# Chunk rows transposed by DMA from SBUF to SBUF, and one transposing transfer per tile

**Profiler page.** How to read it: one execution, slowest core, us unless ns; L and a number is a source line. 1 busy time by engine, 2 the same in 40 slices (tenths; PEclk the granted TensorE clock), 3 DMA queues, 4 the chain that set the end, 5 groups by cost and what they waited for, 6 DMA issues and landing times.

```text
span 1175.9 us, 35174 instructions
## 1 busy us (share of the span) xinstructions
PE 1086.0 (92%) x11426; PEld 934.4 (79%) x11426; DVE 857.4 (73%) x1757; ACT 661.3 (56%) x1211; POOL 685.8 (58%) x494
## 2 busy tenths in 40 slices
PE   4666789999999999999999999999999999999995
PEld 2322478888888889889898888888888989889885
DVE  5899699696978969698796978969697643333331
ACT  6864446657574565646556465564755545455442
POOL 1035448486675857668585775848668575343343
PEclk9787899999999999999999999999999999999998
DMA  9998345554565544554564555655553575443422
GB/s 293 291 324 237 105 75 115 67 114 84 87 114 72 127 72 80 119 77 122 67 129 72 86 112 81 118 70 100 98 84 63 74 154 68 65 60 50 51 26 24
DMA packets 213457, 124.24 MB, mean 106 GB/s; under 512 B 144663, under 2 KB 205615, under 8 KB 211630
## 3 DMA queue, kind: packets, MB, share of 16 engines
q0 software_dynamic: 45024, 46.59, 27.2%
q1 hardware_dynamic: 168270, 75.39, 27.1%
HBM read 38.85 MB, written 59.63 MB: 84 GB/s over the span
## 4 chain that ended last, share of the span: by engine, by line
PE 65%; DVE 20%; ACT 9%; issue 3%; DMA 1%; DVEq 0%; POOL 0%; ACTq 0%; SPq 0%; PEldq 0%; POOLq 0%
PE psum L1139 11%; PE psum L1142 10%; PE psum L1141 10%; PE psum L1107 7%; PE psum L1110 7%; PE psum L1109 7%; PE psum L1108 7%; DVE hidden L905 5%; PE psum L1122 4%; DVE prod L669 4%; ACT junk L475 3%; PE psum L1045 2%; ACT hidden L511 1%; PE psum L1066 1%; ACT yT L492 1%
## 5 line engine op out<-in xcount | busy, mean ns | idle before, releaser
L406 POOL DMA_INDIRECT out_rows<-late,xg x238 | 399.5, 1679 | 332.1 <-ACT late L533 168.2
L905 DVE SCALAR_TENSOR_TENSOR hidden<-psum,hidden 128x512 f16<-128x512 f32 x476 | 313.9, 686 | 252.4 <-ACT hidden L511 249.7
L1139 PE MATMUL psum<-w2s,hidden 128*128 x1904 | 469.3, 246 | 0.8 <-DVE hidden L905 0.7
L1141 PE MATMUL psum<-w2s,hidden 128*128 x1904 | 468.4, 246 | 0.0
L1142 PE MATMUL psum<-w2s,hidden 128*128 x1904 | 468.3, 246 | 0.0
L511 ACT ACTIVATE hidden<-psum 128x512 f16<-128x512 f32 x476 | 270.7, 595 | 332.7 <-PE psum L1122 201.0
L1107 PE MATMUL psum<-st,w1s 128*128 128x256 f16 x832 | 226.9, 273 | 0.7
L1110 PE MATMUL psum<-st,w1s 128*128 128x256 f16 x832 | 226.8, 273 | 0.0
L1108 PE MATMUL psum<-st,w1s 128*128 128x256 f16 x832 | 226.8, 273 | 0.0
L1109 PE MATMUL psum<-st,w1s 128*128 128x256 f16 x832 | 226.8, 273 | 0.0
L1139 PEld LDWEIGHTS psum<-w2s,hidden 128*128 128x128 f16 x1904 | 185.9, 98 | 26.0 <-issue 21.1
(11 more groups left out here) (182 smaller groups left out, 1308.1 us busy)
## 6 DMA issues: line engine op xcount, KB each, us to landing
xb<-in_x SPq DMA_DIRECT2D x12, 1344.0 KB
out_rows<-zeros SPq DMA_DIRECT2D x19, 576.0 KB
st<-sorted_rows SPq DMA_TRANSPOSE x312
st<-in_moe_w SPq DMA_DIRECT2D x5, 768.0 KB, 9.5
out_rows<-late,xg POOLq DMA_INDIRECT x238
wb<-in_weight_gen SPq DMA_DIRECT2D x14, 224.0 KB
w2s<-in_moe_w SPq DMA_DIRECT2D x3, 768.0 KB, 13.5
xg<-sorted_rows SPq DMA_DIRECT2D x119, 10.0 KB, 2.0
```

The source lines that it names most:

```text
L406: pool.indirect_dma_start(out=out, out_offset=bass.IndirectOffsetOnAxis(ap=xg[:, t % XB, s, E:E + 1].bitcast(I32), axis=0), in_=yo[t % NB] ...
L905: v.scalar_tensor_tensor(hl[:, hq, :].rearrange("p j t -> p (j t)"), psH[q][:, :], 0.0, hh[:, hq, :].rearrange("p j t -> p (j t)"), ALU.ma ...
L1139: nc.tensor.matmul(o, hh[:, j, hs], hi, start=(j == 0 and first), stop=False, skip_group_check=True)
L1141: nc.tensor.matmul(o, hh[:, j, hs], lo, start=False, stop=False, skip_group_check=True)
```

**Old kernel.**

| what | value |
|---|---|
| median of 3 runs | 1177.98 us (1177.76 to 1179.09) |
| the profiled execution's own time | 1177.79 us |
| its span | 1175.9 us |
| granted TensorE clock, mean | 0.976 |
| TensorE matmul busy | 1086.0 us (92%) |
| VectorE, ScalarE, GpSimd busy | 857.4 (73%), 661.3 (56%), 685.8 (58%) us |
| chain that ended last | TensorE 65%, VectorE 20%, ScalarE 9%, issue 3%, DMA 1% |
| first up-pair matmul (L1122) in the chain | 550.92, then 587.84, 595.97, 604.07, 612.17, 620.71 us |
| landing of a tile's gates, xg, after its issue | 2.0 us |

**Task.**

```python
B, S, D, H, K = 4, 3584, 192, 8, 7
N, E, F = 14336, 8, 1024

w = exp(weight_gen - max(weight_gen, axis=-1)); w = w / (sum(w, axis=-1) + 1e-9)
x_pad = concatenate([zeros((B, K - 1, D)), x], axis=1)
out = einsum("bshk,bskhg->bshg", w, x_pad[:, idx].reshape(B, S, K, H, D // H))
x = out.reshape(B * S, D)

logits = x @ w_gate
noise_scale = log1p(exp(x @ w_noise))
noisy_logits = logits + noise_scale * noise
top2 = argpartition(-noisy_logits, 2, axis=1)[:, :2]
top2_w = exp(top2_l - max(top2_l)); top2_w /= sum(top2_w) + 1e-9
for e in range(E):
    for k in range(2):
        mask = top2[:, k] == e
        h = maximum(x[mask] @ w1[e], 0.0)
        out[mask] += top2_w[mask, k, None] * (h @ w2[e])
```

**Patch.** From the fourth chunk on, TensorE's 24 transposes of a chunk and ScalarE's four copies are gone. SyncE issues eight transposing transfers, one per 128 rows of three blocks, from the rows in SBUF to `yTs` in SBUF, once the rows are written and the last chunk's logits are done, ahead of the waits for tile `sure(n - 1)`. The logits move from slots 27 to 30 to slots 28 to 31 and wait for the transfers. A tile's rows come in one transposing transfer in place of three. ScalarE makes the upper copies in the first slot of a tile in place of the second. `yT` is four buffers instead of two; for the room, `junk` and `zeros` lie in other tensors. VectorE no longer waits for the copies before it writes the tap weights to the PSUM bank that the transposes used.

```diff
-AT_HIGH, AT_LOW, AT_SHIFT, AT_TR, AT_EXPW, AT_SQUARES, AT_NORM = 23, 24, 25, 26, 27, 29, 31
+AT_HIGH, AT_LOW, AT_SHIFT, AT_EXPW, AT_SQUARES, AT_NORM = 23, 24, 25, 27, 29, 31
+AT_LOGITS = (28, 29, 30, 31)
...
-        yT = [sb(f"yT{i}", [P, 2 * 3 * P], F16) for i in range(2)]
+        yTs = sb("yT", [P, C * 3 * P], F16)
+        yT = [yTs[:, g * 6 * P:(g + 1) * 6 * P] for g in range(C // 2)]
...
-                for b in range(3):
-                    sp.dma_start(xT[t % XB][:, b, :], xs[bass.ds(r, T), b * P // 2:(b + 1) * P // 2].bitcast(F16),
-                                 transpose=True).then_inc(x_tile[t % XB], 16)
+                sp.dma_start(xT[t % XB][:, :, :], xs[bass.ds(r, T), 0:D].bitcast(F16), transpose=True
+                             ).then_inc(x_tile[t % XB], 16)
...
+            def transpose_rows(n):
+
+                sp.wait_ge(rows_ready, n * 4 + 1)
+                sp.wait_ge(logits_done, n)
+                for c in range(C):
+                    sp.dma_start(yTs[:, c * 3 * P:(c + 1) * 3 * P].rearrange("p (b t) -> p b t", b=3),
+                                 rows[n][:, c, 0:D].bitcast(F16), transpose=True).then_inc(yT_loaded[c // 2], 16)
...
                 for n in range(2, CHUNKS + 1):
+                    if t == sure(n - 1) and ALONE <= n < CHUNKS:
+                        transpose_rows(n)
                     if t == sure(n - 1):
...
-                    if AT_TR <= slot < AT_TR + C // 2:
-                        copy_group(n, slot - AT_TR)
...
-                    if q == 1 and t + 1 < TILES:
+                    if q == 0 and t + 1 < TILES:
                         upper_operands(t + 1)
...
-                if n > ALONE:
-                    dve.wait_ge(yT_ready, n * (C // 2))
...
-            def logits(n, g, depth):
-                pe.wait_ge(yT_ready, n * (C // 2) + g + 1)
+            def logits(n, g, depth=C // 2):
+                if n < ALONE:
+                    pe.wait_ge(yT_ready, n * (C // 2) + g + 1)
+                else:
+                    pe.wait_ge(yT_loaded[g], (n - ALONE + 1) * 2 * 16)
...
-                if n < CHUNKS and AT_TR <= slot <= AT_TR + C // 2:
-                    route_group(n, slot - AT_TR)
+                if n < CHUNKS and slot in AT_LOGITS:
+                    logits(n, AT_LOGITS.index(slot))
```

More of the change, by code:

```diff
@@ L63 @@
 BEYOND = 1.0e6
-MEMSETS, CONSTS = 13, 9
+MEMSETS, CONSTS = 12, 9
 NB = 4
@@ L138, in build @@
         nsq = sb("nsq", [P, 3], F32)
-        junk = sb("junk", [P, (C + HALO) // 2 * D], BF16)
         nbits, xscale = (sb(n, [P, 1], U32) for n in ("nbits", "xscale"))
@@ L142, in build @@
         rows_sb = sb("rows", [P, C, WORDS], F32)
-        yT = [sb(f"yT{i}", [P, 2 * 3 * P], F16) for i in range(2)]
+        yTs = sb("yT", [P, C * 3 * P], F16)
+        yT = [yTs[:, g * 6 * P:(g + 1) * 6 * P] for g in range(C // 2)]
+        half_x = (C + HALO) // 2 * D
+        junk = [(yTs[:, 0:half_x] if n in (1, 2) else prod[1][:, 0:half_x // 2].bitcast(F16)).bitcast(BF16)
+                for n in range(CHUNKS)]
         wg = sb("wg", [P, 2, 2 * E], F32)
@@ L164, in build @@
         ids = sb("ids", [P, COLS], I32)
-        zeros = sb("zeros", [P, D], F32)
         pads = sb("pads", [P, TH, WORDS], F32)
+        zeros = pads[:, 0, 0:D]
         ones8 = sb("ones8", [P, E], F32)
@@ L208, in build @@
         psY, psEnd = bank[4:6], bank[6]
-        psT = {depth: tuple(bank[i][:, 0:3 * P].bitcast(F16) for i in banks) for depth, banks in ((1, (6,)), (2, (3, 5)))}
+        psT = [bank[i][:, 0:3 * P].bitcast(F16) for i in (3, 5)]
         psTaps = bank[6][:, 0:C * H * K].rearrange("p (m k) -> p m k", k=K)
@@ L229, in build @@
              "counts_done macc_ready padrow_ready pads_written table_ready vchain").split())
+        yT_loaded = [sem(f"yT_loaded{g}") for g in range(C // 2)]
         x_loaded = [sem(f"x_loaded{i}") for i in range(2)]
@@ L358, in _ @@
         def _(pool):
-            pool.memset(zeros[:, :], 0.0).then_inc(zeros_set, 1)
+            pool.memset(pads[:, :, :], 0.0).then_inc(zeros_set, 1)
             init = [pool.memset(t[:, :], v) for t, v in (
@@ L362, in _ @@
                 (macch, 0.0), (done, 0.0), (ends, 0.0), (delta, BEYOND))]
-            init += [pool.memset(pads[:, :, :], 0.0), pool.memset(rows_sb[:, :, D:], 0.0)]
+            init += [pool.memset(rows_sb[:, :, D:], 0.0)]
             for ins in init:
@@ L367, in _ @@
             pool.wait_ge(pool_init, MEMSETS)
+            pool.wait_ge(zeros_set, 1)
             last = []
@@ L470, in x_squares @@
                     act.wait_ge(x_loaded[n == 1], 16 * (1 if n < 2 else n if first_column(n) else n + B + 2))
-                half = (C + HALO) // 2 * D
+                half = half_x
                 for h in halves:
@@ L474, in x_squares @@
                         act.wait_ge(squares, 2 * n + h)
-                    act.activation(junk[:, :], xb[n][:, h * half:(h + 1) * half], ACT.Square, accum_out=nsq[:, h:h + 1]
+                    act.activation(junk[n], xb[n][:, h * half:(h + 1) * half], ACT.Square, accum_out=nsq[:, h:h + 1]
                                    ).then_inc(squares, 1)
@@ L485, in high_rows, with copy_group @@
                 act.activation(rows[n][:, :, 0:D // 2].bitcast(F16), mix[n][:, :, :], ACT.Copy).then_inc(hi_done, 1)
-            def copy_group(n, g, depth=1):
+            def copy_group(n, g, depth):
                 act.wait_ge(transposed, n * (C // 2) + g + 1)
@@ L491, in copy_group @@
                     act.wait_ge(yT_used, n * (C // 2 - 1) + g + 1 - depth)
-                act.activation(yT[g % depth][:, :], psT[depth][g % depth], ACT.Copy).then_inc(yT_ready, 1)
+                act.activation(yT[g % depth], psT[g % depth], ACT.Copy).then_inc(yT_ready, 1)
             def softplus_exp(n):
@@ L514, in upper_operands @@
             def upper_operands(t):
-                act.wait_ge(x_tile[t % XB], (t // XB + 1) * (3 * 16))
+                act.wait_ge(x_tile[t % XB], (t // XB + 1) * 16)
                 o = act.value_load(off[0:1, t:t + 1], min_val=0, max_val=(E - 1) * F) * (W1E // F)
@@ L1065, in transpose_group @@
                     for b in range(3):
-                        last = nc.tensor.transpose(psT[depth][g % depth][:, (3 * j + b) * P:(3 * j + b + 1) * P],
+                        last = nc.tensor.transpose(psT[g % depth][:, (3 * j + b) * P:(3 * j + b + 1) * P],
                                                    r16[:, 2 * g + j, b * P:(b + 1) * P], identh[:, :])
                 last.then_inc(transposed, 1)
-            def logits(n, g, depth):
-                pe.wait_ge(yT_ready, n * (C // 2) + g + 1)
+            def logits(n, g, depth=C // 2):
[3 more added lines that the diff above has]
+                    pe.wait_ge(yT_loaded[g], (n - ALONE + 1) * 2 * 16)
                 for j in range(2):
@@ L1090, in ranks @@
                                  ).then_inc(ranks_done, 1)
[L1092 to L1098, removed]
             def up(t, q, o1):
@@ L1220, in _ @@
             pe.wait_ge(w2_low, E)
-            pe.wait_ge(x_tile[0], 3 * 16)
+            pe.wait_ge(x_tile[0], 16)
             at = offsets(0)
@@ L1238, in _ @@
                         if q == 2:
-                            pe.wait_ge(x_tile[(t + 1) % XB], ((t + 1) // XB + 1) * (3 * 16))
+                            pe.wait_ge(x_tile[(t + 1) % XB], ((t + 1) // XB + 1) * 16)
                             at = offsets(t + 1)
```

**After the run.** Slower: a run takes 0.72% more time than it did.

The changed kernel takes 1185.52 us, median of five runs (1183.11 to 1190.39), against 1177.76 us before (five runs, 1175.87 to 1179.09): 1.0072 times as long, with a 95% interval of 1.0057 to 1.0087. It is slower; 1158 us was forecast. The profiled execution took 1184.48 us, its span is 1182.7 us. One correction: the first tile's pair matmuls start at 140.44 us in the trace before, not near 340 us as the text under the table of before has it. There are eleven chunks with tiles beside them, and the counts of eight and nine in the earlier trace rows are for those after 330 us.

What follows compares the result with a forecast made beforehand. TensorE was taken to set the pace; 1.4 + 1.6 + 0.5 = 3.5 us per chunk at best, against a 1.3 us stall, net 1.8 expected, 11 x 1.8 = 20: 1178 - 20 = 1158 us, range 1138 to 1190.

Steps and rivals of the forecast that it cites:

- a gain of 3.5 us per chunk at best: At the chunk boundary: 1.4 us transposes, 1.6 us pair stalls and 0.5 us logits' wait go; 38 us over eleven chunks.
- a new stall of 1.3 us: Per chunk, at the last logits: due at about 629.4, while the eighth transfer lands near 630.7.
- TensorE's relief: Four transpose sets of 0.34 us, 1.4 us per chunk, go, and the logits' 0.5 us wait for ScalarE's copy.
- The queue's cost: SyncE's queue: 1.3 us estimated per transposing transfer of a chunk's rows, so the eighth leaves at 628.7.
- The rival that the forecast named: Queue cost follows blocks, 1.8 us per transfer; last logits wait 5.5 us, chunks lose 2 us each: 1200 us; slower overall 0.25.
- The landing: Eighth transfer leaves SyncE's queue at 628.7 and lands near 630.7, taking the 2.0 us of the gates' load.
- The stalls of the pair matmuls: Up pairs' stalls on upper copies (1.0 us per chunk) and VectorE (0.6) hang on ScalarE's queue, which loses four copies.
- part of the new stall taking the place of the old ones: At the chunk boundary: the new stall of some 1.3 us per chunk comes partly in place of the later stalls.
- hardly later: On SyncE's queue: the load behind the eight transfers is hardly delayed, and one transfer in place of three shortens it.

**Why the prediction was wrong.**

The forecast was 1158 us, from a gain of 3.5 us per chunk at best, less a new stall of 1.3 us and some allowance. The kernel took 1185.52 us, 7.8 us more than before. The main cause: the eight transfers that turn a chunk's rows can't start before the rows are written, leave SyncE's queue one after another for 11 us, and land 1.5 to 4.2 us after they leave, so TensorE stands at the chunk's logits for 26.2 us in all, 2.4 us per chunk, where it had saved 2.0 us per chunk by giving the transposes up. With the wait for them taken away (logits on a constant tile) the kernel took 1175.70 us, and with the transfers left out too 1164.75 us: the transfers cost 20.8 us, 9.8 through the wait and 11 more that show once the wait is gone.

**TensorE's relief, 1.4 us of transposes and 0.5 us of waits per chunk, was right in sum.** Without wait and transfers the last two tiles of a chunk (the last is its boundary tile) took 8.10 + 8.58 us against 8.59 + 10.15 before, 2.06 us less. The 0.5 us was the idle time of the weight loads ahead of the logits; the logits' matmuls themselves had stood 2.4 us in nine chunks, 0.3 us each, and what made up the rest is not shown, so some of the agreement is luck.

**The queue's cost was nearly right.** 1.3 us per transfer was estimated; a block of eight took 10.3 to 11.6 us, 1.29 to 1.45 each. The rival that the forecast named, a cost that follows the number of 128-wide blocks, is not what happened: a tile's whole 256 rows of three blocks go in one transfer of 1.24 us, where one block of the same rows took 1.23 (3.69 us for three, gaps included).

**The landing was mis-sized, and only the last logits were held against it: the first step that failed.** The forecast let the eighth transfer land 2.0 us after it left the queue, as a tile's gates had landed after their issue in the median of the trace before, found the last logits 1.3 us late by that, and took this for the whole stall. It was 2.4 us per chunk. At the 23 places where TensorE waited, the pair of logits started 1.5 to 4.2 us after its second transfer had left the queue (the last pairs 1.7 to 3.8 us), and 20.6 of the 26.2 us were waits at the first three of a chunk's four pairs, which were not laid against their transfers at all; the last pair waited at six of eleven boundaries, 5.6 us in all. In the kernel with one transfer per tile and the earlier upper copies alone, a tile's transposing transfer landed 3.4 us after its issue began in the median, about 2.2 us after it left the queue, so 2.0 was not far off as a median of such transfers; but they took from 2.9 to 5.1 us there too, and TensorE waits for the late ones. The chunk's transfers run beside scatters and the load of the next chunk's x and go from SBUF to SBUF; what these add was not separated. The gates' own median rose from 2.0 to 3.0 us in the changed kernel, but to 2.9 us already without the chunk's transfers. The Trainium skill, page "DMA: Bandwidth & Descriptors", section "Anatomy of one DMA — SWDGE (gpsimd) path", puts a fixed cost of about 2.0 us on one DMA, most of it the wait for the write's receipt, for transfers that GpSimd issues. The gates' 2.0 us before, issued by SyncE, agree; the transposing transfers here, at 2.8 to 5.5 us from the start of their issue to the logits that waited for them, do not.

**The stalls of the pair matmuls, 1.6 us per chunk, did not go, the second step that failed.** They were put down to ScalarE's queue. ScalarE lost four copies and did the upper copies earlier, and the first two tiles of a chunk still took 18.3 us together (8.95 + 9.37, before 9.07 + 9.18). The name of the engine that a wait ends on misled: by the trace the time is set by VectorE's program from the boundary on, with ScalarE's steps for the noise scale (log1p(exp)) in it. The chain that ended last runs through these without a gap from 632.02 us to the second tile's pairs at 649.22 us before; a kernel with less of this work was not run. VectorE's work on the lower halves of the hidden values (`low_hidden`) before and after, from the first of it behind the boundary to the last quarter that the second tile's pairs need:

```profile
632.02 1.29 DVE L905 SCALAR_TENSOR_TENSOR hidden<-psum,hidden 128x512 f16<-128x512 f32 x2 [4.37 <-ACT hidden L511]
...
648.39 0.68 DVE L905 SCALAR_TENSOR_TENSOR hidden<-psum,hidden 128x512 f16<-128x512 f32 x1
```

```profile
637.73 1.29 DVE L916 SCALAR_TENSOR_TENSOR hidden<-psum,hidden 128x512 f16<-128x512 f32 x2 [7.05 <-issue]
...
654.11 0.68 DVE L916 SCALAR_TENSOR_TENSOR hidden<-psum,hidden 128x512 f16<-128x512 f32 x1
```

648.39 - 632.02 and 654.11 - 637.73 are 16.4 us both times. VectorE starts on it 1.1 to 1.2 us after TensorE has begun the boundary's pairs (630.79 before, 636.67 after), so a stall ahead of them is not absorbed behind them either: in the trace after, VectorE stood 7.05 us until 637.73. The forecast had counted on part of the new stall taking the place of the old ones. With the two other parts of the change alone (one transfer per tile, earlier upper copies) the kernel took 1177.15 us, as before; with the upper copies put back in the changed kernel 1184.83 us, as the changed kernel.

**Two costs were not in the forecast.** The granted clock fell to its lower level for about 3.4 us around and behind a stall of 2.3 to 2.7 us at three boundaries, where the boundary tile took 12.8 us in place of 10.8 (mean of the other eight); part of that 2.0 is the longer stall. And the load of the next rows behind the transfers was called "hardly later", which holds at most while TensorE is slow enough: with TensorE relieved and not waiting, 34.3 us of ScalarE's waits at eleven boundaries are for those rows, and leaving the transfers out is worth 1175.70 - 1164.75 = 11 us. Beside TensorE's own transposes the same transfers, read by nobody, cost 4.7 us (1181.85 against 1177.15).

So per chunk: 2.0 us saved (8.59 + 10.15 against 8.10 + 8.61 of the run without the wait), nothing from the pairs, and about 2.75 us of wait and clock added at the boundary tile (11.36 against the 8.61 of the run without the wait), which with 0.1 us more at the first two tiles gives the 0.78 us lost.

**What to carry to other kernels.**

Before work is moved from an engine to transfers, lay the transfers out in time from the event that lets them start: their count times the queue's cost of one, plus a landing taken from transfers of the same kind in the same busy stretch, against the moment of each use, not of the last alone; here 11 us and a landing of 1.7 to 3.8 stood against some 11, from the rows being written at 618.3 us to their last use due at 629.4 us, and most of the waiting was at the uses before it. In this kernel a stall that named ScalarE as its releaser was not relieved by relieving ScalarE, since the chain from the last common point stayed as long, and a stall placed just ahead of the other engines' work for the next stretch was added to it, not hidden. Look also for the transfer that comes next on the same queue: it is the wait that appears when the first one is gone.

**What the runs showed of the hardware.**

A transposing transfer's time on SyncE's queue hardly depends on its size here: 1.23 us for 256 rows of one 128-wide block (3.69/3), 1.34 us for 128 rows of three (10.72/8), and 1.24 us for 256 rows of three. Putting three into one took the queue's time for a tile's rows from 3.7 to 1.24 us and, together with the earlier upper copies, moved the kernel's time not at all (1177.15 against 1177.26 us); the queue has 0% of the chain that ended last before.

The landing of transposing transfers: a tile's rows, DRAM to SBUF, about 2.2 us after they left the queue in the median (3.4 us from the start of the issue, 2.9 to 5.1 in all, in the kernel without the chunk's transfers); a chunk's rows, SBUF to SBUF and beside other traffic, 1.5 to 4.2 us after, where TensorE waited for them.

The clock: at three boundaries of the changed kernel (stalls of 2.58, 2.32 and 2.65 us) the granted clock then fell to its lower level, and at another one a stall of 2.76 us was followed by 1.00. With the logits' wait taken away it fell at two boundaries, behind stalls of 2.8 and 2.2 us. What tells them apart was not settled.
